# A recurrent attention state held compact: 48 rows and columns for each head

## What was changed

The state `st` and the buffer `stn` lose the columns that belong to no head; the state's keys `kst` lose their padding to 64. Each head's products with the state are done by themselves, on a half or a quarter of TensorE's array. `ks` goes in two turns: in the first, group 0 takes the heads in the lower rows and group 1 those in the upper rows, in the second the other way round, with a wait on the whole first turn (`ks_half`) in between. The mask is gone, and VectorE copies 192 columns where it multiplied 384.

```diff
-        kst = sb("kst", [128, 2, G * PAIRS, 2, HALF])
+        kst = sb("kst", [128, 2, G * H, D])
-        st = sb("st", [128, 2, G * PAIRS, 2, HALF])
-        stn = sb("stn", [128, G * PAIRS, 2 * D])
+        st = sb("st", [128, 2, G * PAIRS, D])
+        stn = sb("stn", [128, G * PAIRS, D])
...
             # advance, on GpSimd
-                    nc.gpsimd.tensor_tensor(held(s, g), held(s, g), heads(stn, g, PAIRS).rearrange("p a (h d) -> p a h d", d=D), ALU.add).then_inc(st_out, 1)
+                    nc.gpsimd.tensor_tensor(held(s, g), held(s, g), heads(stn, g, PAIRS), ALU.add).then_inc(st_out, 1)
...
             # state, on VectorE
-                    nc.vector.tensor_tensor(heads(stn, g, PAIRS), bank[:, 6 + g, 0:DM].rearrange("p (a e) -> p a e", a=PAIRS),
-                                            wide(own, PAIRS), ALU.mult).then_inc(stn_out, 1)
+                    nc.vector.tensor_copy(heads(stn, g, PAIRS), bank[:, 6 + g, 0:PAIRS * D].rearrange("p (a d) -> p a d", a=PAIRS)).then_inc(stn_out, 1)
...
             # ks, on TensorE
-                for g in range(G):
-                    if s >= 1:
-                        pe.wait_ge(o_out, s * G - G + g + 1)
-                    else:
-                        pe.wait_ge(pool_set_up, 5)
+                if s >= 1:
+                    pe.wait_ge(o_out, s * G)
+                else:
+                    pe.wait_ge(pool_set_up, 4)
+                for turn in range(2):
+                    if turn:
+                        pe.wait_ge(ks_half, s + 1)
                     for a in range(PAIRS):
-                        last = mm(bank[:, 6 + g, 96 * a:96 * a + 96], kqT[:, u, PAIRS * g + a, 1, :], st[:, u, PAIRS * g + a, :, 0:D], start=True, stop=True)
-                    last.then_inc(ks_ready, 1)
+                        for g in range(G):
+                            hh = g ^ turn
+                            h, rows = 2 * a + hh, slice(HALF * hh, HALF * hh + D)
+                            last = mm(bank[:, 6 + g, D * h:D * h + D], kqT[rows, u, PAIRS * g + a, 1, :], st[rows, u, PAIRS * g + a, :], start=True, stop=True)
+                            if a == PAIRS - 1 and turn:
+                                last.then_inc(ks_ready, 1)
+                    if not turn:
+                        last.then_inc(ks_half, 1)
...
             # state, on TensorE
-                        last = mm(bank[:, 6 + g, 96 * a:96 * a + 96], kst[:, s % 2, PAIRS * g + a].rearrange("p h d -> p (h d)"),
-                                  x1[:, DM * g + 96 * a:DM * g + 96 * a + 96], start=True, stop=True)
+                        for hh in range(2):
+                            h = 2 * a + hh
+                            last = mm(bank[HALF * hh:HALF * hh + D, 6 + g, D * a:D * a + D], kst[:, s % 2, H * g + h, :],
+                                      x1[:, DM * g + D * h:DM * g + D * h + D], start=True, stop=True)
...
             # out_state, on TensorE
-                    mm(bank[:, 6 + g, C * a:C * a + C], st[:, s % 2, PAIRS * g + a].rearrange("p h d -> p (h d)"), qT[:, PAIRS * g + a, :],
-                       start=a == 0, stop=False, skip_group_check=True)
+                    for hh in range(2):
+                        rows = slice(HALF * hh, HALF * hh + D)
+                        mm(bank[rows, 6 + g, C * a:C * a + C], st[rows, s % 2, PAIRS * g + a, :], qT[rows, PAIRS * g + a, :],
+                           start=a == 0, stop=False, skip_group_check=True)
```

More of the change, by code:

```diff
@@ L60, in attention @@
     ALU, ACT, AX = mybir.AluOpType, mybir.ActivationFunctionType, mybir.AxisListType
-    ident, own = cf[:, 0:128], cf[:, 512:608]
+    ident = cf[:, 0:128]
     with ExitStack() as ctx:
@@ L109, in attention @@
         y_ready, yh_out, p_ready, p_out, pt_ready, pt_out = (sem(n) for n in ("y_ready", "yh_out", "p_ready", "p_out", "pt_ready", "pt_out"))
-        ks_ready, r0s_out, r0h_out = (sem(n) for n in ("ks_ready", "r0s_out", "r0h_out"))
+        ks_half, ks_ready, r0s_out, r0h_out = (sem(n) for n in ("ks_half", "ks_ready", "r0s_out", "r0h_out"))
         x0_ready, x0_out, ax_ready, r1h_out = (sem(n) for n in ("x0_ready", "x0_out", "ax_ready", "r1h_out"))
@@ L146, in held @@
         def held(s, g):
-            return heads(st[:, s % 2], g, PAIRS)[:, :, :, 0:D]
+            return heads(st[:, s % 2], g, PAIRS)
         block = ctx.enter_context(nc.Block())
@@ L230, in normalised @@
             def normalised(s, dst):
-                return nc.gpsimd.tensor_tensor(dst[:, :, :, 0:D], kraw[:, s % 3, :].rearrange("p (a h d) -> p a h d", h=2, d=D),
+                return nc.gpsimd.tensor_tensor(dst, kraw[:, s % 3, :].rearrange("p (a h d) -> p a h d", h=2, d=D),
                                                per_head(nrm[:, 3 + s % 2, :]), ALU.mult)
@@ L239, in keys @@
                     pool.wait_ge(kT_ready, s * 4)
-                normalised(s, kn).then_inc(kn_done, 1)
+                normalised(s, kn[:, :, :, 0:D]).then_inc(kn_done, 1)
                 pool.wait_ge(kn_done, s + 1)
@@ L248, in state_keys @@
                     pool.wait_ge(st_ready, (s - 1) * G)
-                normalised(s, kst[:, s % 2]).then_inc(kst_done, 1)
+                normalised(s, kst[:, s % 2].rearrange("p (a h) d -> p a h d", h=2)).then_inc(kst_done, 1)
             def values(s):
@@ L284, in _ @@
             squares(0)
-            nc.gpsimd.memset(kst[:, :, :, :, D:HALF], 0.0).then_inc(pool_set_up, 1)
             nc.gpsimd.memset(st[:], 0.0).then_inc(pool_set_up, 1)
@@ L288, in _ @@
             nc.gpsimd.tensor_scalar(betar[:], beta[:], RES, None, ALU.mult).then_inc(pool_set_up, 1)
-            pool.wait_ge(pool_set_up, 5)
+            pool.wait_ge(pool_set_up, 4)
             pool.wait_ge(s_const, 32)
@@ L1495, in constants @@
     eye, upper = (i == t) * 1.0, (i < t) * 1.0
-    d, e = np.arange(C)[:, None], np.arange(2 * D)[None, :]
-    own = ((d // HALF == e // D) & (d % HALF < D)) * 1.0
-    c32 = np.concatenate([eye, upper, -upper, upper, own], 1).astype(np.float32)
+    c32 = np.concatenate([eye, upper, -upper, upper], 1).astype(np.float32)
     levels = [eye, eye + ((t % 2 == 1) & (i == t - 1))]
@@ L1514, in program @@
     with ExitStack() as ctx:
-        cf = ctx.enter_context(nc.sbuf_tensor("cf", [128, 608], f32))
+        cf = ctx.enter_context(nc.sbuf_tensor("cf", [128, 512], f32))
         ch = ctx.enter_context(nc.sbuf_tensor("ch", [128, LEVELS + 2, 128], f16))
```

## The computation

```python
k_n = k / (np.linalg.norm(k, axis=-1, keepdims=True) + 1e-06)
state = np.zeros((B, H, D, D))
for t in range(S):
    kt, vt, bt = k_n[:, :, t], v[:, :, t], beta[:, :, t, None]
    y[:, :, t] = np.einsum('bhd,bhde->bhe', q[:, :, t], state)
    v_old = np.einsum('bhde,bhd->bhe', state, kt)
    state = state + bt[:, :, :, None] * np.einsum('bhd,bhe->bhde', kt, vt - v_old)
```

## The kernel as it stood

| what | value |
|---|---|
| median of 3 runs | 1052.78 us (1052.51 to 1054.59) |
| the profiled execution's own time | 1054.95 us |
| its span in the profile | 1053.1 us |
| PE busy | 954.0 us (91%) |
| PEld busy | 816.8 us (78%) |
| DVE busy | 597.0 us (57%) |
| ACT busy | 490.2 us (47%) |
| POOL busy | 287.3 us (27%) |

### Profiler output for the unedited kernel

The page is one execution under the profiler, slowest core; times in us unless marked ns, Lnnn a source line. Parts: engine busy times, 40 slices in busy tenths (PEclk is TensorE's granted clock), DMA queues, the critical chain, the costliest instruction groups (busy, mean ns, idle before and its releaser), DMA issues. The chain is left out here.

```text
span 1053.1 us, 23791 instructions
## 1 busy us (share of the span) xinstructions
PE 954.0 (91%) x8819; PEld 816.8 (78%) x8820; DVE 597.0 (57%) x1121; ACT 490.2 (47%) x874; POOL 287.3 (27%) x263
## 2 busy tenths in 40 slices
PE   5689999999999699999999999999961499999996
PEld 3578888888888588888888888888850388888986
DVE  6567777777776376544545445454446145445443
ACT  3466666666667465434434444344330133333332
POOL 5656666666654000000000000000000122322322
PEclk9889999999999999999999999999995699999999
DMA  5112233223211589466675675756549977771260
GB/s 146 47 47 77 78 77 77 78 78 74 64 34 33 152 281 309 173 250 210 209 239 179 229 242 206 244 205 213 214 153 388 341 265 277 267 276 38 73 230 13
DMA packets 97271, 178.69 MB, mean 170 GB/s; under 512 B 7866, under 2 KB 66546, under 8 KB 97200
## 3 DMA queue, kind: packets, MB, share of 16 engines
q1 hardware_dynamic: 93968, 170.33, 48.4%
q0 software_dynamic: 2944, 6.75, 1.9%
q10 hardware_dynamic: 288, 0.61, 0.2%
HBM read 111.14 MB, written 68.92 MB: 171 GB/s over the span
## 5 line engine op out<-in xcount | busy, mean ns | idle before, releaser
L963 DVE TENSOR_TENSOR g<-r 128x512 f32<-128x512 f32 x96 | 66.4, 692 | 177.1 <-ACT r L901 176.8
L901 ACT ACTIVATE r<-bank_d 128x512 f32<-128x512 f32 x96 | 57.4, 598 | 211.1 <-PE bank_d L1012 211.1
L1365 POOL MEMSET xg<- 128x393 f32 x1 | 0.4, 427 | 453.6 <-POOLq L756 453.6
L1010 PE MATMUL bank_d<-xh,wi_l 128*128 128x512 f32 x288 | 114.8, 399 | 8.3 <-DVE wi_l L945 8.3
L1010 PE MATMUL bank_d<-gh,wo_l 128*128 128x512 f32 x288 | 112.9, 392 | 0.0
L1011 PE MATMUL bank_d<-xl,wi_h 128*128 128x512 f32 x288 | 112.8, 392 | 0.0
L1012 PE MATMUL bank_d<-xh,wi_h 128*128 128x512 f32 x288 | 112.6, 391 | 0.0
L1011 PE MATMUL bank_d<-gl,wo_h 128*128 128x512 f32 x288 | 112.3, 390 | 0.0
L1012 PE MATMUL bank_d<-gh,wo_h 128*128 128x512 f32 x288 | 112.2, 390 | 0.0
L335 ACT ACTIVATE P<-bank_a 128x512 f16<-128x512 f32 x120 | 66.8, 600 | 86.1 <-PE bank_a L612 86.1
L465 DVE TENSOR_TENSOR yh<-bank_a,ch 128x512 f16<-128x512 f32 x144 | 92.4, 682 | 21.8 <-PE bank_a L594 21.8
(11 more groups left out here) (184 smaller groups left out, 2178.2 us busy)
## 6 DMA issues: line engine op xcount, KB each, us to landing
er<-w SPq DMA_DIRECT2D x48, 512.0 KB, 5.2
w_high<-eh SPq DMA_DIRECT2D x48, 512.0 KB, 2.7
w_low<-el SPq DMA_DIRECT2D x48, 512.0 KB, 3.9
w1h<-w_high SPq DMA_DIRECT2D x8, 1536.0 KB, 7.2
w1l<-w_low SPq DMA_DIRECT2D x8, 1536.0 KB, 10.6
w2h<-w_high SPq DMA_DIRECT2D x8, 1536.0 KB, 15.0
w2l<-w_low SPq DMA_DIRECT2D x8, 1536.0 KB, 18.8
x_rows<-row SPq DMA_DIRECT2D x24, 196.5 KB, 3.3
```

Source lines behind the costliest of these rows:

```text
L901: nc.scalar.activation(r[:, f % 2], bank[:, f % 4, :], ACT.Relu).then_inc(r_done, 1)
L963: nc.vector.tensor_tensor(g[:, f % 2], r[:, f % 2], r[:, f % 2], ALU.mult).then_inc(g_done, 1)
L1010: mm(dst, al, bh, start=first, stop=False)
```

## Measured

Run time stayed within half a per cent, up by 0.37%.

The change is slower: 1057.54 us (1056.07 to 1058.67, 7 runs) against 1053.81 us for the kernel before on the same chip (1052.51 to 1054.59, 7 runs). The ratio is 1.0037, 95% interval 1.0026 to 1.0049: 3.7 us lost.

What follows compares the result with a forecast made beforehand. The prediction took TensorE to set the pace, limited by 128-column weight loads. Its terms, 1.3 + 4.8 - 5.6, came to about 0.5 us more: 1053 us, range 1045 to 1065.

Steps and rivals of the forecast that it cites:

- the wait between the turns of the keys' product: Keys' product: the wait drains the array and exposes a load, perhaps 0.4 us in 12 steps, 4.8 us more.
- the output's product in quarters: Output's product with the state: 384 records at 67 ns take 25.7 us against 24.4 before, 1.3 us more.
- the state's update: Update's product on TensorE: 320 records at an estimated 45 ns take 14.4 us against 20.0, 5.6 us less.
- what would make the change faster: Update's records at 30 ns (9.6 us) and a turns' wait of 0.2 us a step: near 1046 us; faster side 0.34.
- the step that turned them into time: Where the change acts, TensorE sets the pace, busy 29.15 of 30 us, so its time for three products counts.
- 64-row halves to run side by side with no gain in records: Keys' product: the two row halves' 128-column loads overlap, so 25.7 us again, no gain.
- The rival in which half loads run one after the other: Keys' product: row-half loads in sequence at 140 ns a record, 54 us, time about 1081 us; chance one in seven.

## Looking back

### Why the time came near the prediction, and where the prediction failed

**The main cause.** The keys' product in two turns costs 0.50 us in every steady step (27.38 us against 26.88 with that part alone; the kernel is then 0.85% slower, 0.55 to 1.15). The rest of the change gives back only 0.26 us a step (26.62 us with all but the keys' product, where the state stayed padded and GpSimd put the halves in place; 0.25% faster, 0.13 to 0.36). 0.50 less 0.26 is the 0.24 us by which the step grew, from 26.88 to 27.12 us. Ten such steps, with 1.0 us more between the last two keys' products, come to 3.4 us beside the 3.7 us measured; what the clock adds and the later stages take off stands below.

**The forecast** was 1053 us, 0.5 us more than before, with 1045 to 1065 and the largest chance on slower. It added 4.8 us for the wait between the turns of the keys' product and 1.3 us for the output's product in quarters, and took off 5.6 us for the state's update. The time of 1057.5 us lies in the range, on the side that had the largest chance, but that is partly luck. By the steps the three terms came to 5.0, 0 and -2.6 us, and 1.0 us came from the last distance between two keys' products, for which the forecast had no term. The output's term was too high by 1.3 us and the update's saving too large by 3.0, which partly cancel.

The forecast also named what would make the change faster: at 30 ns a record for the update and 0.2 us for a wait it saw the kernel near 1046 us. Both nearly came true (29 ns and 0.26 us), and the kernel took 1057.5 us. So it was not the sizes of the records that kept the change from being faster; what failed is the step that turned them into time.

**The keys' product.** The forecast took 64-row halves to run side by side with no gain in records, and 0.4 us a step for the wait between the turns, a figure for which it gave no row. The records do overlap: with four turns, the eight loads of 128 columns in one turn take 0.52 us from the first start to the last end, with the last alone near 0.19, so they start every 47 ns or so; the full-array loads started every 115 ns (sixteen in 1.84 us). The rival in which half loads run one after the other, near 1081 us, falls. The whole part cost 0.50 us against the 0.4 forecast: the wait is 0.26 us of it, if the first wait costs what a further one does (two more such waits made the step 0.52 us longer). The other 0.24 is not the wait: start to start, the merge ahead became 0.10 us longer and the first transpose behind 0.05, and 0.09 is left of the product's own 0.35 (2.19 against 1.84). The Trainium skill, in "TensorEngine Tiling (Array Packing)", Key Properties, says that a change of the tiling mode drains the engine and that tiles load and multiply in parallel. The 0.10 us ahead of the product and the overlapping loads agree with both. Ahead of the other two products, which the change puts on halves and quarters too, the merge also became 0.09 us longer.

What the steps leave out: the last distance between two keys' products, where little other work is left, grew by 1.0 us, from 19.76 to 20.75 us. There the product behind, which applies the inverse to the result, waited 1.36 us for its input in the change, against 0.47 and 0.46 us for the two groups before; both groups' results now come only at the end of the second turn. First the kernel before, then the change:

```profile
351.66 0.36 PE L643 MATMUL bank_a<-r0h,PT 128*128 128x48 f16 x8 [0.47 <-ACT r0h L351]
352.48 0.36 PE L643 MATMUL bank_a<-r0h,PT 128*128 128x48 f16 x8 [0.46 <-ACT r0h L351]
...
358.46 0.82 PE L649 MATMUL bank_a<-r0h,PT 128*128 128x48 f16 x16 [1.36 <-ACT r0h L350]
```

**The state's update: the failed step.** The forecast said that the lighter copy on VectorE would "bring little; what counts is how long TensorE takes for three products", and credited the update with its whole saving on TensorE, 5.6 us. The product fell twice as far as that, from 20.0 to 9.2 us, 29 ns a record against the estimated 45. With 10.8 us in place of 5.6 the forecast's own sum would have made the change 4.7 us faster; it was 3.7 us slower. Of the 0.98 us that the product saved in each steady step only 0.26 was kept, 2.6 us in ten steps; the rest came back in the merges of the same step.

In the stretch behind this product VectorE had been busy in the kernel before with a single gap of 0.11 us, so TensorE and VectorE were both close to their limit there. The step followed VectorE: from its copies of the update to its next operation it took 1.13 us before. With the short product and two copies a group that became 1.54 us, and the step grew by 0.42; with the same products and one copy a group it became 0.86 us, and the step shrank by 0.26. So the lighter copy (0.61 us a step against 1.01 for the masked product) is what let the update pay. What the short product would give with a copy as long as before was not tried; on a line between these two runs it would be about nothing (an estimate). The step's average had hidden this: VectorE busy 23.63 us of 30 looked like spare time, but not in this stretch.

**The output's product.** The forecast had 1.3 us more for quarters. The step did not change (26.88 us with that part alone), though the median of that kernel lay 1.06 us above the one before, which stays unexplained. Its records took 25.1 us in the change, 24.4 before and 23.4 with that part alone; these sums hold stretches at half clock, which the steady step does not.

**The clock.** In the profiled execution of the change TensorE spent one more stretch at half its clock in the middle of the stage (windows; the clock is the third value from the end):

```profile
165.00:171.00 6.00, 5.94 (x125) 5.21 (x122) 3.90 (x9) 5.11 (x10) 4.60 (x4) 1.00 0.21 55
171.00:177.00 6.00, 5.93 (x83) 5.74 (x82) 2.31 (x4) 4.00 (x8) 6.00 (x3) 0.72 0.36 81
177.00:183.00 6.00, 5.45 (x129) 4.52 (x127) 3.90 (x7) 4.57 (x10) 3.20 (x4) 1.00 0.69 152
```

The step in which this falls took 28.45 us and not 27.12, 1.3 us more. The mean granted clock over a run was 0.959 in the seven runs of the change, 0.958 in the four with the keys' product alone in two turns and 0.954 to 0.955 with four turns; it was 0.964 in 38 runs of the kernel before and 0.963 to 0.964 in the kernels without turns. So the turns go with a lower clock. How much of the 3.7 us this makes is open: the steps and the last distance already come to 3.4 us, the half-speed stretches of the profiled pair add some 2.5 us before the stage's last keys' product (1.2 in the first full step, 1.3 in the one above), and the later stages were 2.3 us shorter in the one profiled execution of the change than in that of before. No run here separates the clock from the waits.

### What to carry to other kernels

Before a product is made shorter, look on the timeline at the engine that takes over its result, in that stretch and not in the average: where that engine has no gap, the product's saving may be worth no more than what its own work shrinks by, and the lighter copy may be the better half of the change (here 0.98 us saved on TensorE made the step 0.42 us longer with a longer copy and 0.26 us shorter with a lighter one). Splitting a product so that a wait on the first half stands between the halves costs a drain, here 0.26 us each time, and the narrower operands gave nothing back: the keys' product took 2.19 us where it had taken 1.84. Other work put in between might hide the drain; that was not tried. And test the parts one by one: here all but one of them together made the kernel 0.25% faster, and the change with that one was 0.37% slower.

### What the runs showed of the hardware

Float32 products on column halves with 48 columns on both sides took 29 ns a record (9.2 us for 320), against 125 ns for 128-column weights on the full array (20.0 us for 160); the forecast had estimated 45. The Trainium skill, in "TensorE: Matmul & The Clock Gate", section "LDWEIGHTS (loading the stationary operand)", states that a load's time goes by columns and not by rows. The mean duration of single float32 loads here agrees: in the kernel before a load took 186 ns at 64 rows (`gram`) and 192 at 128 rows (the update), both of 128 columns, but 122 with 48 columns (`out`).

VectorE took as long for a copy of 48 partitions as of 128: 355 ns (median of 40) against 346 (median of 20), both 192 columns of float32 out of PSUM. Two half copies a group took VectorE 1.51 us a step, one whole copy 0.61.

After the first 70 us of the execution, TensorE's granted clock fell from 2.4 to 1.2 GHz within about 2 us of the end of a keys' product in each of the three profiled kernels with turns, and rose again some 3.5 us later: between 171 and 177 us in the change, 336 and 342 us with the keys' product alone in two turns, 201 and 207 us and again 342 and 347 us with four turns. Windows of the last:

```profile
195.00:201.00 6.00, 5.90 (x121) 5.02 (x116) 3.61 (x9) 5.49 (x10) 4.61 (x4) 1.00 0.24 63
201.00:207.00 6.00, 5.90 (x78) 5.62 (x79) 2.31 (x4) 3.58 (x7) 6.00 (x3) 0.72 0.30 72
```

The kernels without turns showed full clock from 66 to 355 us. In the two windows above TensorE was busy 5.90 of 6.00 us on both sides of the fall, so the busy time does not show it here; only the clock does.
